# Keys and queries turned from the token layout, beta loaded once, two parts of the matmul array in use

## The diff under test

The tokens of a head move from `HEADS[h ^ b]` to `HEADS[h]`, where its features are. Queries get the layout of `k_rows`, and keys and queries are turned by one small matmul with the identity for each head and chunk instead of transposes of 128x128; the separate load of keys for turning goes. Beta is loaded once for all groups, laid out as the inversion wants it. The squared lengths of the keys are taken from the diagonal of the Gram matrix, and what follows from them is worked out between its transpose and the inversion. The values get two buffers. The turned keys of the next group but one are made before `write`, and their Gram products are split around the second chunk's last products. The inverse is handed on before the last update of the state. Places in on-chip memory and the semaphores' counts follow; they are left out here.

```diff
--- before.py
+++ after.py
 SUBTRACT0 = (3, 4)
-UPDATE0 = (13, 14)
-SUBTRACT1 = (17, 18)
-NORMS = (8, 9, 10, 11, 22, 23, 24, 25, 26, 27, 28, 29)
-LATE_NORMS = tuple(range(BLK - 1 - len(NORMS), BLK - 1))
...
-    def by_token(a):
-        return a.rearrange("b n (g c t) d -> g c t (b n) d", c=GROUP, t=CHUNK)
-
-    k_in, v_in = by_slot(k), by_slot(v)
-    q_tokens, k_tokens = by_token(q), by_token(k)
-    beta_in = beta.rearrange("b n s -> (b n) s").rearrange("(p h) (g c t) -> h g c t p", h=2, c=GROUP, t=CHUNK)
+    q_in, k_in, v_in = by_slot(q), by_slot(k), by_slot(v)
+    beta_in = beta.rearrange("b n s -> (b n) s").rearrange(
+        "(b i h) (g c x t) -> h b c x i g t", b=QUADS, h=2, c=GROUP, x=2, t=BLK)
...
 
         def tokens(h, b):
-            return HEADS[h ^ b]
+            return HEADS[h]
...
         def _(sp):
             def load(src, g, dst, loaded):
-                for h in range(2):
-                    for c in range(GROUP):
-                        for b in range(QUADS):
-                            sp.dma_start(dst[tokens(h, b), c * PAIRS + b * QP:c * PAIRS + (b + 1) * QP],
-                                         src[h, g, c][:, b * QP:(b + 1) * QP],
-                                         allow_slow_non_contiguous=src is beta_in).then_inc(loaded, 16)
-
-            def load_pad(src, g, dst, loaded):
                 for c in range(GROUP):
-                    sp.dma_start(dst[c * CHUNK:(c + 1) * CHUNK, :, 0:D], src[g, c]).then_inc(loaded, 16)
+                    for h in range(2):
+                        sp.dma_start(dst[HEADS[h], c * PAIRS:(c + 1) * PAIRS], src[h, g, c]).then_inc(loaded, 16)
 
             def load_k(g):
                 load(k_in, g, k_rows[g % AHEAD], k_loaded[g % AHEAD])
-                load(beta_in, g, b_raw[g % AHEAD], k_loaded[g % AHEAD])
...
             def body(g, par, nxt, nxt2):
-                if nxt2:
-                    sp.wait_ge(made, after("kt", g + 1, TURN - 1))
-                    load_pad(k_tokens, g + 2, k_pad, kp_loaded)
+                if nxt2 and g > 0:
+                    sp.wait_ge(upd_done, TURNS * g)
+                    load_k(g + 2)
+                if nxt:
                     if g > 0:
-                        sp.wait_ge(upd_done, TURNS * g)
-                        load_k(g + 2)
+                        sp.wait_ge(resid_ready, TURNS * g)
+                    load(v_in, g + 1, v_raw[1 - par], v_loaded[1 - par])
...
-                if nxt:
-                    sp.wait_ge(resid_ready, TURNS * g + TURNS)
-                    load(v_in, g + 1, v_raw, v_loaded)
                 if nxt2:
                     sp.wait_ge(made, after("qt", g + 1, TURN - 1))
...
+                    load(q_in, g + 2, q_rows, q_loaded)
+
             load_k(0)
-            load_pad(q_tokens, 0, q_pad, qp_loaded)
-            sp.wait_ge(made, after("kt", 0, TURN - 1))
-            load_pad(k_tokens, 1, k_pad, kp_loaded)
+            load(q_in, 0, q_rows, q_loaded)
             load_k(1)
-            load(v_in, 0, v_raw, v_loaded)
+            load(v_in, 0, v_raw[0], v_loaded[0])
             sp.wait_ge(made, after("qt", 0, TURN - 1))
-            load_pad(q_tokens, 1, q_pad, qp_loaded)
+            load(q_in, 1, q_rows, q_loaded)
...
             def lengths(g):
-                act.wait_ge(norm_step, NORM * g + 4)
-                act.activation(norm[:, 1], norm[:, 0], ACT.Sqrt).then_inc(length_done, 1)
+                act.wait_ge(prob_ready, g + 1)
+                act.activation(norm[:, 1], diagonal, ACT.Sqrt).then_inc(length_done, 1)
...
-                    turned("kt", g + 2, 0, k_turned[par])
-                    turned("kt", g + 2, 1, k_turned[par])
+                    for j in range(TURN):
+                        wide("kt", g + 2, j, k_turned[par])
                 written(g, 1)
...
+                take(g, 7)
                 if nxt2:
-                    turned("kt", g + 2, 2, k_turned[par])
-                    turned("kt", g + 2, 3, k_turned[par])
-                take(g, 7)
+                    wide("kw", g + 2, 0, gram[par])
+                    wide("kw", g + 2, 1, gram[par])
                 read(g, 1)
                 high_w(g, (5, 6))
                 if nxt2:
-                    for j in range(WIDE):
-                        wide("kw", g + 2, j, gram[par])
+                    wide("kw", g + 2, 2, gram[par])
+                    wide("kw", g + 2, 3, gram[par])
...
+            for h in range(2):
+                for x in range(2):
+                    for c in range(GROUP):
+                        for b in range(QUADS):
+                            first = h * HALF + x * BLK + c * PAIRS + b * QP
+                            act.dma_start(b_all[first:first + QP], beta_in[h, b, c, x]).then_inc(b_loaded, 16)
...
+            def norms(g, par):
+                def step(ins, n):
+                    ins.then_inc(norm_step, 1)
+                    dve.wait_ge(norm_step, NORM * g + n)
+
+                dve.wait_ge(length_done, g + 1)
+                step(dve.tensor_scalar(norm[:, 2], norm[:, 1], 1e-30, None, ALU.max), 1)
+                step(dve.reciprocal(norm[:, 3], norm[:, 2]), 2)
+                step(dve.tensor_tensor(norm[:, 4], diagonal, norm[:, 3], ALU.mult), 3)
+                step(dve.tensor_tensor(norm[:, 5], norm[:, 4], norm[:, 1], ALU.add), 4)
+                step(dve.tensor_scalar(norm[:, 7], norm[:, 5], 0.5, 1e-6, ALU.mult, ALU.add), 5)
+                step(dve.reciprocal(norm[:, 6], norm[:, 7]), 6)
+                dve.wait_ge(b_loaded, 256)
+                step(dve.tensor_tensor(norm[:, 4], norm[:, 6], b_all[:, g], ALU.mult), 7)
+                step(dve.tensor_tensor(b_prob[:], norm[:, 4], norm[:, 6], ALU.mult), 8)
+                dve.transpose(length[:, par], norm[:, 7]).then_inc(norm_step, 1)
...
                 dve.transpose(l_prob[:], gram[par][:, :, 0:BLK].rearrange("q p t -> q t p")).then_inc(prob_ready, 1)
-                dve.wait_ge(norm_step, NORM * g + NORM)
-                dve.transpose(b_prob[:], b_hat[:]).then_inc(prob_ready, 1)
+                norms(g, par)
...
+                if nxt:
+                    give_blocks()
                 for b in range(QUADS):
                     update(1, b)
-                if nxt:
-                    give_blocks()
...
 
-            def turn_pairs(kind, g, j, src):
-                out = bank(kind, g, j)
-                for i in range(4):
-                    pair = 4 * j + i
-                    mm = pe.transpose(out[:, i * 128:(i + 1) * 128], src[:, 2 * pair:2 * pair + 2].rearrange("q h d -> q (h d)"), ident[:])
-                mm.then_inc(made, 1)
-
-            def grams(g, c, par):
-                pe.wait_ge(copied, after("kt", g, TURN - 1))
-                out = [bank("kw", g, QUADS * c + b) for b in range(QUADS)]
+            def turn(kind, g, c, src):
+                out = [bank(kind, g, QUADS * c + b) for b in range(QUADS)]
                 for i in range(QP):
                     for b in range(QUADS):
                         for h in range(2):
-                            both = k_turned[par][feats(h), c * PAIRS + b * QP + i].rearrange("q (x t) -> q x t", x=2)
-                            for x in range(2):
+                            rows = tokens(h, b)
+                            mm = pe.matmul(out[b][feats(h), i * CHUNK:(i + 1) * CHUNK], src[rows, c * PAIRS + b * QP + i],
+                                           ident[rows, rows], start=True, stop=True)
+                        if i == QP - 1:
+                            mm.then_inc(made, 1)
+
+            def grams(g, c, par):
+                pe.wait_ge(copied, after("kt", g, QUADS * c + 1))
+                out = [bank("kw", g, QUADS * c + b) for b in range(QUADS)]
+                for i in range(QP):
+                    for x in range(2):
+                        for b in range(QUADS):
+                            for h in range(2):
+                                both = k_turned[par][feats(h), c * PAIRS + b * QP + i].rearrange("q (x t) -> q x t", x=2)
                                 first = tokens(h, b).start + x * BLK
                                 mm = pe.matmul(out[b][first:first + BLK, i * CHUNK:(i + 1) * CHUNK], both[:, x],
                                                both[:, ::-1] if x else both, start=True, stop=True)
-                        if i == QP - 1:
-                            mm.then_inc(made, 1)
+                            if i == QP - 1 and x:
+                                mm.then_inc(made, 1)
...
+                pe.wait_ge(*k_there(g))
+                for c in range(GROUP):
+                    turn("kt", g, c, k_rows[g % AHEAD])
                 for c in range(GROUP):
...
-                    turn_pairs("qt", g, j, q_pad)
+                pe.wait_ge(q_loaded, 64 * g + 64)
+                for c in range(GROUP):
+                    turn("qt", g, c, q_rows)
...
-                    pe.wait_ge(kp_loaded, 32 * (g + 2) + 32)
```

(114 more changed lines are left out.)

## What the kernel has to compute

```python
# q, k, v: (4, 8, 768, 48); beta: (4, 8, 768); fp32
k_n = k / (norm(k, axis=-1) + 1e-06)
for t in range(768):
    y[t] = q[t] @ state                          # per batch and head, state 48x48
    v_old = state.T @ k_n[t]
    state += beta[t] * outer(k_n[t], v[t] - v_old)
# x = y as (3072, 384); then experts (8 x 384x1024x384, weights from 8 Sinkhorn rounds)
# and (x @ w1) * (x @ w2) @ w3 @ w_out
```

## The kernel as it stood

| | |
|---|---|
| time, median of 3 | 2330.99 us (2329.94 to 2333.14) |
| profiled execution's own time | 2332.02 us |
| span of the profile | 2330.3 us |
| busy TensorE, VectorE, ScalarE, GpSimd | 2188.8, 685.9, 510.6, 470.0 us |
| mean granted TensorE clock | 0.951 of full speed |
| DMA packets, of these under 512 bytes | 160649, 129456 |

### Profiler output for the unedited kernel

How to read it: one execution, slowest core, us unless ns; L and a number is a source line. 1 busy time by engine, 2 the same in 40 slices (tenths; PEclk the granted TensorE clock), 3 DMA queues, 4 the chain that set the end, 5 groups by cost and what they waited for, 6 DMA issues and landing times.

```text
span 2330.3 us, 41663 instructions
## 1 busy us (share of the span) xinstructions
PE 2188.8 (94%) x16734; PEld 1823.7 (78%) x16734; DVE 685.9 (29%) x1216; ACT 510.6 (22%) x940; POOL 470.0 (20%) x399
## 2 busy tenths in 40 slices
PE   4698887899999999999999999999999999999996
PEld 3576676688888888888888888887888888788885
DVE  6756674422222222212222222212221222211111
ACT  2343434111211211121121112112112111322221
POOL 1212224000211221121130123103112111422321
PEclk7688867899999999999999999999999999999998
DMA  8344421000200010020020001002000100100000
GB/s 145 58 85 69 67 51 50 28 20 9 63 9 9 24 44 9 5 63 9 9 58 10 9 18 54 9 5 63 9 9 27 41 9 5 55 14 13 14 20 20
DMA packets 160649, 74.95 MB, mean 32 GB/s; under 512 B 129456, under 2 KB 146864, under 8 KB 160560
## 3 DMA queue, kind: packets, MB, share of 16 engines
q1 hardware_dynamic: 158544, 68.91, 13.1%
q10 hardware_dynamic: 2016, 4.72, 0.6%
HBM read 67.22 MB, written 6.39 MB: 32 GB/s over the span
## 4 chain that ended last, share of the span: by engine, by line
PE 77%; DMA 2%; issue 1%; SPq 1%; DVE 1%; ACT 0%; POOL 0%; ACTq 0%; DVEq 0%; POOLq 0%
PE mbank L1167 32%; PE mbank L1181 32%; PE mbank L1338 8%; PE mbank L1353 4%; DMA stage<-in_moe_w_dram 2%; SPq L957 1%; DVE h_lo L1071 0%; POOL weights L1013 0%; ACT h_hi L1045 0%; DVE x_lo L1300 0%; DMA stage<-v3o 0%; ACT weights L1059 0%; ACT x_hi L1279 0%; DVE stage L1316 0%; ACT x_lo L1263 0%
## 5 line engine op out<-in xcount | busy, mean ns | idle before, releaser
L1167 PE MATMUL mbank<-x_hi,weights 128*128 x2304 | 713.2, 391 | 15.1 <-DVE h_lo L1071 13.5
L1181 PE MATMUL mbank<-h_hi,weights 128*128 128x512 f32 x2304 | 709.9, 389 | 0.0
L1071 DVE SCALAR_TENSOR_TENSOR h_lo<-mbank,h_hi 128x512 fp32r<-128x512 f32 x384 | 265.6, 692 | 974.7 <-ACT h_hi L1045 974.6
L1167 PEld LDWEIGHTS mbank<-x_hi,weights 128*128 128x128 f32 x2304 | 433.3, 188 | 108.5 <-DVE h_lo L1071 12.4
L1181 PEld LDWEIGHTS mbank<-h_hi,weights 128*128 128x128 f32 x2304 | 433.1, 188 | 90.2
L1045 ACT ACTIVATE h_hi<-mbank 128x512 fp32r<-128x512 f32 x384 | 229.5, 598 | 1203.6 <-PE mbank L1167 1203.6
L1167 PE MATMUL mbank<-x_lo,weights 128*128 x1152 | 449.9, 391 | 0.0
L1181 PE MATMUL mbank<-h_lo,weights 128*128 128x512 f32 x1152 | 448.4, 389 | 0.0
L1009 POOL TENSOR_TENSOR acc<-acc,scaled 128x512 f32 (+1 forms) x126 | 160.2, 1299 | 1009.2 <-DVE scaled L1088 1009.2
L1167 PEld LDWEIGHTS mbank<-x_lo,weights 128*128 128x128 f32 x1152 | 217.1, 188 | 45.3
L1181 PEld LDWEIGHTS mbank<-h_lo,weights 128*128 128x128 f32 x1152 | 216.4, 188 | 45.0
(11 more groups left out here) (129 smaller groups left out, 1289.5 us busy)
## 6 DMA issues: line engine op xcount, KB each, us to landing
stage<-in_moe_w_dram SPq DMA_DIRECT2D x64, 192.0 KB, 6.6
p_wide<-p_rows SPq DMA_DIRECT2D x48, 256.0 KB, 3.1
stage<-in_moe_w_dram SPq DMA_DIRECT2D x84, 128.0 KB
k_pad<-in_k_dram SPq DMA_DIRECT2D x12, 384.0 KB, 7.6
k_rows<-in_k_dram SPq DMA_DIRECT2D x48, 96.0 KB, 3.3
q_pad<-in_q_dram SPq DMA_DIRECT2D x12, 384.0 KB, 6.4
v_raw<-in_v_dram SPq DMA_DIRECT2D x48, 96.0 KB, 2.8
out_dram<-stage SPq DMA_DIRECT2D x24, 192.0 KB
```

Source lines behind the costliest of these rows:

```text
L1071: dve.scalar_tensor_tensor(h_lo[:, f % RING], banks[f % 2][:], 0.0, h_hi[:, f % RING].bitcast(F32), ALU.max, ALU.subtract).then_inc(low_h, 1)
L1167: mm = pe.matmul(banks[f % 2][:], w[:, k, f], x[:, tile], start=first, stop=(k == K - 1 and x is x_lo))
L1181: mm = pe.matmul(banks[2 + K * s + k][:], w[:, f, cols], h[:, f % RING], start=(f == 0 and w is w2_hi and h is h_hi), stop=(f == FC - 1 an ...
```

## Timing with the edit

New time over old: 1.0045, so close to no change.

| | before | after |
|---|---|---|
| time, median of 5 runs beside each other | 2329.94 us (2325.23 to 2333.14) | 2338.70 us (2333.99 to 2344.20) |
| ratio, 95% interval | | 1.0045 (1.0025 to 1.0064) |
| span of the profiled execution | 2330.3 us | 2333.9 us |
| until the experts' first matmul | 416 us | 425 us |
| mean granted TensorE clock | 0.951 | 0.978 |

A forecast was written before the change was run, and what follows sets the result against it. TensorE, taking instructions in order, was held to bound the attention stage, with the experts' stage unchanged. 78 us added less 23 us gained made 55 us more, about 2385 us; predicted 2384 us, 8 times in 10 between 2352 and 2420 us.

The forecast's parts named there:

- 78 us of added work: Attention stage, TensorE: longer small products, Gram products and turning of keys and queries add 13 us a group, 78 in six.
- 23 us of gains: Attention stage: first inversion some 8 us sooner, and 15 us of TensorE's idle time closed by splitting the Gram products.
- two parts of the array cost about twice as much as four: Attention products on TensorE: 64 instructions took 1.15 us on four parts, 2.03 us on two.
- the 7 us a group: Residual, gates with delta, keys with delta, keys with queries: each grows about 0.9 us, twice a group.
- The Gram products: Attention stage, TensorE: they lose array parts too, adding an estimated 2 us in each group.
- the turns: Turning keys or queries: 128 instructions on two parts replace 16 full transposes, adding 2 us, twice a group: 4 us.
- What is added to it comes almost whole onto the path that sets the end: Attention stage: TensorE, in order and busy 56.9 of 64 us, passes nearly all added work into the time.
- strongest way to the other side: Attention stage: clock 0.99 instead of 0.85 returns 45 us; earlier start and closed gaps 42; near 2314 us; faster 0.07.
- A third of the idle gaps, 15 us,: Steady groups: splitting Gram products around other work may close a third of TensorE's 7 idle us a group, 15 in all.
- the first inversion would begin 8 us sooner: Start of the attention stage: without the second key load, squares and beta waits, it may begin some 8 us sooner.

## Review

### Why the prediction was wrong

The main cause of the outcome: the change did add its work to TensorE, 64.8 busy us by the profile, but TensorE's time until the experts was not made of work of a fixed length. It idled 28.6 us less, and operations that nobody changed took 28.5 us less, at a granted clock of 0.91 instead of 0.77 in the mean until the experts. Some 8 us were left, and the time rose from 2329.94 to 2338.70 us. The prediction had 78 us of added work against 23 us of gains. The runs split the outcome so: with four parts put back into the kernel after, the time was 2316.05 us beside 2328.56, so the rest of the change gains 12.5 us instead of 23; two parts on top of it cost 22 us for 58.9 busy us, instead of 78.

- *That two parts of the array cost about twice as much as four* was right. State with keys went from 1.15 to 2.07 us per 64 instructions, keys with queries from 1.16 to 2.08, keys with delta from 0.90 to 1.61. By the groups' busy time these three and gates with delta grew by 42 us, as the 7 us a group of the prediction say. The Trainium skill ("TensorEngine Tiling (Array Packing)", Key Properties) says that tiles of the array run independently, weight loads too; these durations agree.
- *The Gram products* were put at 12 us, a figure that no row showed, and grew by 4.8; *the turns* at 24 us and grew by 18 (33.1 to 51.1 us). Both old figures are from a lower clock, so the growth looks smaller than it is at one clock.
- *"What is added to it comes almost whole onto the path that sets the end"* is the step that failed. It took TensorE's 56.9 busy us in a steady group of 64 us as work of a fixed length, so that added work would lengthen the path by nearly all of itself. It did not: the stretch from 134 to 326 us had a granted clock of 0.82 before and 1.00 after. The weight product, unchanged, fell from 60.1 to 50.0 us, state with queries from 33.2 to 26.7. Before, the clock left 1.00 in a slice of 8 us with 4.35 us of work among the Gram products and was at 0.52 in a fully busy slice 24 us later. With the parts alone changed in the kernel before, the touched products grew by 44.2 us and the time by 7.4 (2335.93 beside 2328.56 us), at a clock of 0.96. The prediction named a clock near the full one as its strongest way to the other side, worth 45 us, but had it together with all gaps closed, for a time of 2314 us.
- That added work by itself is paid back in part is shown by useless matmuls of 55 us, which change nothing else: put into the kernel before they cost 28 us and lift the clock from 0.82 to 0.93; put into the kernel after, already at 1.00, they cost about 37 us. By the intervals that is 23 to 33 us and 30 to 44 us, so the size of the difference is uncertain; its direction is what the account of both traces says (untouched work shorter by 21.2 and by 6.1 us). The Trainium skill ("TensorE: Matmul & The Clock Gate", Part 1) calls the throttled clock the default state, which activity releases; these runs agree.
- That the higher clock gave back 28.5 us *of the time* is not shown. In 39 runs of the kernel before the mean clock was 0.947 to 0.957 in 23 and 0.963 to 0.969 in 16, and the mean times were 2328.4 and 2330.2 us. If the experts' stage kept its 0.99, the second set had an estimated 0.08 more until the experts (0.0146 of 2330 us, over 416 us), nearly the step from 0.77 to 0.87 that two parts alone brought, and was no faster. So nothing shows that a higher clock alone would have made the kernel before shorter.
- *A third of the idle gaps, 15 us,* was too little: 28.6 us closed. The reason given, Gram products split around other work, is not the main one. With the old order and two parts alone 15.8 us closed, 12.5 us of them in gaps for which the views name no cause; these fell from 26.3 to 13.8 us, and to 12.5 us in the kernel after, but were 25.0 us with four parts put back there. They end 1.2 to 1.7 us after a 16 KB packet of instructions has landed, so TensorE seems to wait in them for its own instructions, which products of twice the length use up more slowly. One wait of 12.1 us for the first inversion went through the rest of the change: there TensorE arrives later and the blocks 2.6 us sooner, and with four parts put back it was 0.9 us.
- *That the first inversion would begin 8 us sooner* did not come true: its first step stands at 28.79 us, beside 28.24. VectorE no longer waits for beta, but for the Gram matrix, which the slower turns bring to 24.25 us, and the lengths are now worked out behind it. In all groups together it waits 61.8 us for their square roots, more than the 52.2 us for beta that went.

What stays open: the account is of one profiled execution each, and it splits the return between shorter operations and shorter gaps without showing what each is worth in time. In the kernel after, of five runs the two with a mean clock of 0.978 and 0.979 were the shortest (2335.62 and 2333.99 us; the three at 0.975 took 2338.70 to 2344.20 us), so the clock may count where TensorE idles less; that was not tried. The wait for instructions is read from timing alone; no run changed how they are supplied. Filling only two gaps of a group with useless work gave 2326.86 us beside 2328.21, no sure gain, at a clock of 0.87 instead of 0.82.

### What to carry to other kernels

Before adding work on an engine that seems busy for 89% of a stretch, read its granted clock there, its gaps, and the durations of one instruction at both levels of the clock. Busy us at the lower clock are not work of a fixed length, and added work can pay for itself in part. But do not book a higher clock as time won: in the kernel before, the runs with a higher mean clock were no shorter. Once the gaps are short and the clock is at 1.00, added work costs more (28 us for 55 us of useless work in the kernel before, some 37 us in the kernel after). So measure a change in the state in which it will be used: two parts cost 7.4 us for 44 us of longer products in the kernel before, and 22 us for 59 us, the turns among them, on top of the rest of this change. Small products spread over four parts of the array are worth having: four parts and the rest of this change were the fastest pair here, 0.51% under the kernel before.

### What was not expected of the hardware

Useless matmuls can be nearly free: 15.4 us of them in gaps cost nothing measurable (ratio 0.9990, 0.9974 to 1.0006), and 55 us in the middle of the work cost 28.

Long runs of very short matmuls seem to outrun the supply of instructions. With runs of 64 instructions that take 18 ns each on four parts (1.15 us / 64), gaps for which the profile shows no releaser come to 26.3 us until the experts; at 32 ns each on two parts (2.07 us / 64) they are 13.8 us. In the seven traces 122 of 123 such gaps end 1.2 to 1.7 us after a 16 KB packet of the instruction queue has landed, which comes once for some 260 instructions of TensorE.
